# The attention stage of a fused attention and two-MLP kernel, rebuilt around pairs of heads

## The chip, the cores and the metric

The kernel runs on one core of one Trainium2 chip. The metric is device microseconds of that core for one execution, median of several runs, lower is better. Engines are named as in the profile: PE (matrix multiply, with PEld for its weight loads), DVE (vector), ACT (scalar), POOL (GpSimd) and SP (which here only issues DMAs).

## The reference, cut to what matters

Three stages follow one another. `q`, `k`, `v` are 2 x 8 x 768 x 64 (batch, head, token, dimension), so there are 16 heads; all arithmetic is float32.

```python
q_bits = (np.einsum('bhsd,dk->bhsk', q, proj) > 0)      # 6 hash bits for each token
k_bits = (np.einsum('bhsd,dk->bhsk', k, proj) > 0)
q_bucket, k_bucket = q_bits @ powers, k_bits @ powers   # bucket numbers 0..63
mask = q_bucket[:, :, :, None] == k_bucket[:, :, None, :]
scores = np.where(mask, q @ k.T / 8, -1e9)
attn = np.exp(scores - max(scores)); attn /= attn.sum() + 1e-9
x = attn @ v                                            # then heads side by side: 1536 x 512
x = (silu(x @ w_gate) * (x @ w_val)) @ w_out            # first MLP, 512 -> 1536 -> 512
h = x @ w_in; out = (max(h, 0) + alpha * min(h, 0)) @ w2_out   # second MLP, 512 -> 2048 -> 512
```

## The kernel before

Everything runs on one core: first the attention of all 16 heads, then the two MLPs for each of the two batches. Every float32 number that goes into a matmul is split into a rounded part (`_hi`) and the rest (`_lo`), and a product is the sum of two or three matmuls of such parts.

**Heads and steps.** A head is worked in six steps `t`, one for each 128 query rows. In a step PE transposes 128 x 768 probabilities (`transposes`, L876) into two units `P` of a ring of three PSUM banks, computes the scores of the tile two steps on (`scores`, L929 and L932, into two further pairs of banks), and does a third of the product with v for an earlier group of three tiles (`values`, L959). DVE takes the row maximum of new scores (`row_max`, L683), makes from it the scale and bias of the exponential (`row_bias`, L693 and L694), and subtracts the rounded part from each transposed unit (`prob_lo`, L673). ACT does the exponential with its row sums (`exps`, L490) and rounds each unit out of PSUM (`read_unit`, L483). Both DVE and ACT read every `P` unit, ACT first, before PE may use the bank again.

**Other work, put into given steps.** The table `PREP` (L53) says in which step PE prepares a later head. `q`, `k` and `l` units transpose the already split parts of q and k (18 transposes a head), `bq` and `bk` units multiply by the hash projection (8 matmuls with 76 output rows or 64 input rows), and DVE turns them into bits (L713, L716). An `R` unit spreads the inverse row sums over a bank so that DVE can scale the product (`x_full`, L737), after the two halves of a product have been added (`move_part` L500 on ACT, `x_sum` L724 on DVE). All this is for one head at a time: outputs of the two heads of a pair go to one half of the 128 partitions each.

**The other engines.** POOL splits q, k and v before they are transposed (`cut`, L347 and L350), copies the rounded q (`q_top`, L389) and makes `x_lo` (L403). SP loads the raw tensors of a head and waits until an earlier head is split. Heads 0 (first five steps) and 12 to 15 are written out, the heads between run in one loop over pairs on each engine (`Fori`). The order on each engine is the order of the code; engines meet at semaphores.

The MLPs begin with `up` (L1021) on PE; its first half-step needs batch 0 of the attention alone, its second waits for all heads.

Of the kernel before, what the change touches and what calls it, by code (L numbers as in the profile page):

```python
# [3 lines left out]

# [15 lines left out]
P = 128  # L20
# [16 lines left out]
FIRST = GROUP + 2  # L37
# [17 lines left out]
PREP_FIRST = [(kind, hf, 0) for kind in ("q", "k", "l", "bq", "bk") for hf in range(2)] + \  # L55
             [(kind, hf, 1) for t in (4, 5) for kind, hf, ahead in PREP[t]]


def ring_plan():


    units = [(kind, hd, hf) for kind, hf, hd in PREP_FIRST]
    for hd in range(HEADS):
        for t in range(NT):
            units += [("P", hd, t, 0), ("P", hd, t, 1)]
            units += [(kind, hd + ahead, hf) for kind, hf, ahead in PREP[t] if hd + ahead < HEADS]
            if hd > 0 and t in (0, GROUP):
                units += [("R", hd - 1, t // GROUP)]
    return units + [("R", HEADS - 1, 0), ("R", HEADS - 1, 1)]
# [3 lines left out]
LOOPS = PAIRS - 2  # L73
UNIT_AT = {u: n for n, u in enumerate(UNITS)}
READ_BY_ACT = ("P", "q", "k", "l")
READ_BY_DVE = ("P", "bq", "bk", "R")


def units_read(by, upto):

    return sum(u[0] in by for u in UNITS[:upto + 1])


def per_head(i, j, count):

    if isinstance(i, int):
        return count(2 * i + j)
    a, b = count(2 + j), count(4 + j)
    assert all(count(2 * n + j) == a + (n - 1) * (b - a) for n in range(LOOPS)), "not a line"
    return i * (b - a) + (2 * a - b)  # L90


def exists(i, j):

    return not isinstance(i, int) or 2 * i + j < HEADS


def moe_attention_kernel(nc, q, k, v, proj, w_gate, w_val, w_out, w2_in, w2_out, alpha, out):

    q_d, k_d, v_d = (x.rearrange("b h (p t) d -> (b h) p (t d)", p=P) for x in (q, k, v))  # L100
# [6 lines left out]
    with ctx:  # L107
# [6 lines left out]

# [11 lines left out]
        raw = sb("raw", [P, 2, 3, NT * D], stack=att)  # L126
        split = sb("split", [P, 2, 2, NT, 2 * D], f32r, att)
        ksplit = sb("ksplit", [P, 2, NT, 3 * D], f32r, att)
        pr_raw = sb("pr_raw", [P, 76], stack=att)
        pr_hi = sb("pr_hi", [P, 76], f32r, att)  # L130
        pr_lo = sb("pr_lo", [P, 76], f32r, att)
        pr_hl = sb("pr_hl", [P, 76], f32r, att)
        thr = sb("thr", [P, 1], stack=att)
        qa = sb("qa", [P, 2, S], f32r, att)
        qb = sb("qb", [P, 2, S], f32r, att)
        ka = sb("ka", [P, 2, S], f32r, att)
        kb = sb("kb", [P, 2, S], f32r, att)
# [23 lines left out]

        const_in = sem("const_in")
        alpha_in = sem("alpha_in")
        const_ok = sem("const_ok")
        pool_step = sem("pool_step")
        pool_turn = sem("pool_turn")
        raw_in = [sem(f"raw_in{n}") for n in range(2)]
        qk_split = sem("qk_split")
        v_split = sem("v_split")
        split_hi = sem("split_hi")  # L170
# [3 lines left out]
        qb_top = sem("qb_top")  # L174
# [5 lines left out]
        inv_ok = sem("inv_ok")  # L180
        av_ok = sem("av_ok")
# [28 lines left out]
        def bank(i, j, kind, *rest):  # L210

            if isinstance(i, int):
                return RING0 + UNIT_AT[(kind, 2 * i + j) + rest] % RING
            found = {UNIT_AT[(kind, 2 * n + j) + rest] % RING for n in range(1, LOOPS)}
            assert len(found) == 1
            return RING0 + found.pop()

        def own(j):

            return (slice(0, D), slice(D, P)) if j % 2 == 0 else (slice(D, P), slice(0, D))  # L220
# [3 lines left out]

        @block.sync
        def _(sp):
            def load_head(i, j):
                slot = j % 2
                hd = 2 * i + j
                if not (isinstance(hd, int) and hd < 2):  # L230

                    sp.wait_ge(qk_split, hd - 1)
                    sp.wait_ge(v_split, hd - 1)
                for n, src in enumerate((q_d, k_d, v_d)):
                    sp.dma_start(raw[:, slot, n, :], src[hd]).then_inc(raw_in[slot], 16)
# [30 lines left out]

            sp.dma_start(pr_raw[0:D, D:D + BITS], proj).then_inc(const_in, 16)
            sp.dma_start(pr_raw[D:P, D:D + BITS], proj).then_inc(const_in, 16)
            load_head(0, 0)
            load_head(0, 1)  # L270
            up(0, 0, 0)
            up(0, 1, 1)
            sp.dma_start(alpha_c[:, :], alpha.rearrange("(f p) -> p f", p=P),
                         allow_slow_non_contiguous=True).then_inc(alpha_in, 16)
            with sp.Fori(1, PAIRS) as i:
                load_head(i, 0)
                load_head(i, 1)
# [26 lines left out]

        @block.gpsimd
        def _(pool):
            steps = [0]

            def step(ins):
# [4 lines left out]


            nc.gpsimd.memset(ident[:, :], 0.0)
            nc.gpsimd.memset(thr[:, :], 0.0)
            step(nc.gpsimd.memset(pr_hi[:, :].bitcast(fp32), 0.0))
            nc.gpsimd.memset(pr_lo[:, :].bitcast(fp32), 0.0)
            nc.gpsimd.affine_select(out=ident[:, :], in_=ident[:, :], compare_op=ALU.not_equal, fill=1.0,  # L320
                                    base=0, pattern=[[-1, P]], channel_multiplier=1)
            step(nc.gpsimd.affine_select(out=thr[:, :], in_=thr[:, :], compare_op=ALU.is_ge, fill=TINY,
                                         base=D + BITS - 1, pattern=[[0, 1]], channel_multiplier=-1))
            pool.wait_ge(const_in, 32)
            pos, negc = slice(D, D + BITS), slice(D + BITS, D + 2 * BITS)
            step(nc.gpsimd.tensor_scalar(pr_raw[:, negc], pr_raw[:, pos], -1.0, 1.0, ALU.mult, ALU.mult))
            both = slice(D, D + 2 * BITS)
            step(nc.gpsimd.tensor_copy(pr_hi[:, both], pr_raw[:, both]))
            step(nc.gpsimd.tensor_tensor(pr_lo[:, both], pr_raw[:, both], pr_hi[:, both].bitcast(fp32), ALU.subtract))
            step(nc.gpsimd.tensor_copy(pr_hl[0:D, :], pr_hi[0:D, :].bitcast(fp32)))  # L330
            nc.gpsimd.tensor_copy(pr_hl[D:P, :], pr_lo[D:P, :].bitcast(fp32)).then_inc(const_ok, 1)

            pool.wait_ge(const_ok, 1)

            pool.sem_inc(xlo_ok, 2)

            pool.sem_inc(slo_ok, 2)

            def settle():


                pool.sem_inc(pool_turn, 1)

# [803 lines left out]
```

## Time and profile before

| | |
|---|---|
| device time, median of 3 runs | 910.92 us (910.84 to 911.0) |
| span of the profiled execution | 913.1 us |
| PE busy | 876.2 us (96%) |
| DVE busy | 580.6 us (64%) |
| ACT busy | 430.5 us (47%) |
| POOL busy | 351.0 us (38%) |
| DMA | 48.53 MB, mean 53 GB/s |

The profiled span is 2.2 us above the median of the runs. Busy shares are averages over two very different stages, attention and MLPs, so the table alone doesn't say what limits either; PE's busy time is also modelled, since matmuls overlap, and the spacing of weight loads tells more.

### The profile page before, as it was taken

What the parts mean: (1) busy time and instruction counts of PE and PEld (TensorE: products, weight loads), DVE (VectorE), ACT (ScalarE), POOL (GpSimd) and SP (SyncE); (2) the same over time, 40 slices, a digit from 0 to 9 for tenths busy, and PEclk for the clock granted to TensorE, in tenths of its full rate; (3) what the DMA queues carried; (4) which work ended last, traced back from release to release, by engine and by line L of the source; (5) the groups of instructions that cost most, each with busy time, mean ns of one, the idle gap of its engine ahead of it and who ended that gap; (6) DMA issues with size and microseconds to landing.
All of it is one profiled execution on the core that took longest, in us unless ns stands there. A gap on an engine that the chain in (4) does not pass through costs nothing.

```text
span 913.1 us, 15071 instructions
## 1 busy us (share of the span) xinstructions
PE 876.2 (96%) x4928; PEld 796.4 (87%) x4928; DVE 580.6 (64%) x950; ACT 430.5 (47%) x769; POOL 351.0 (38%) x289
## 2 busy tenths in 40 slices
PE   5899999999999989999999999999999999999998
PEld 3778777777877879999999998999999999889987
DVE  1799999999999977888303434434888700544333
ACT  2678777887877864434222222224344322222222
POOL 5533344433344213455533322333545543323321
PEclk9999999999999999999999999999999999999999
DMA  4000000100002001211122212214122112222111
GB/s 124 27 27 27 26 26 26 52 26 26 26 26 73 1 1 46 69 48 56 53 64 77 67 63 69 69 34 156 52 69 63 51 53 75 70 69 64 51 57 69
DMA packets 70853, 48.53 MB, mean 53 GB/s; under 512 B 5552, under 2 KB 65456, under 8 KB 70832
## 3 DMA queue, kind: packets, MB, share of 16 engines
q1 hardware_dynamic: 70832, 48.26, 17.4%
q8 instruction: 12, 0.20, 0.1%
q14 instruction: 9, 0.07, 0.0%
HBM read 45.10 MB, written 3.15 MB: 53 GB/s over the span
## 4 chain that ended last, share of the span: by engine, by line
PE 85%; DVE 9%; issue 4%; ACT 1%; DMA 0%; POOL 0%; SPq 0%; DVEq 0%; ACTq 0%; POOLq 0%
PE psum L1009 21%; PE psum L1011 21%; PE psum L1010 21%; PE psum L876 9%; PE psum L959 6%; DVE negmax L683 3%; DVE pt_lo L673 2%; PE psum L929 2%; PE psum L932 2%; DVE o_sum L724 1%; PE psum L899 1%; PE psum L943 1%; ACT pt_hi L483 1%; PE psum L898 1%; DVE rbias L694 1%
## 5 line engine op out<-in xcount | busy, mean ns | idle before, releaser
L413 POOL TENSOR_TENSOR w_lo<-w_raw,w_hi 128x1024 fp32r<-128x1024 f32 x74 | 177.6, 2400 | 275.3 <-ACT w_hi L517 275.3
L1009 PE MATMUL psum<-x_hi,w_hi 128*128 128x384 f32 x640 | 214.7, 335 | 1.7 <-DVE gf L829 1.7
L1011 PE MATMUL psum<-x_hi,w_lo 128*128 128x384 f32 x640 | 214.2, 335 | 0.0
L1010 PE MATMUL psum<-x_lo,w_hi 128*128 128x384 f32 x640 | 213.9, 334 | 0.0
L517 ACT ACTIVATE w_hi<-w_raw 128x1024 fp32r<-128x1024 f32 x74 | 78.3, 1060 | 173.3 <-PE psum L1011 173.2
L800 DVE RECIPROCAL expg<-expg 128x768 f32<-128x768 f32 x24 | 118.9, 4953 | 40.2 <-ACT expg L576 40.2
L1009 PEld LDWEIGHTS psum<-x_hi,w_hi 128*128 128x128 f32 x640 | 120.1, 188 | 4.4 <-issue 2.3
L1010 PEld LDWEIGHTS psum<-x_lo,w_hi 128*128 128x128 f32 x640 | 120.2, 188 | 1.3
L1011 PEld LDWEIGHTS psum<-x_hi,w_lo 128*128 128x128 f32 x640 | 120.1, 188 | 0.0
L827 DVE TENSOR_SCALAR neg<-psum,alpha_c 128x384 f32<-128x384 f32 x64 | 39.3, 614 | 103.7 <-PE psum L1011 103.7
L483 ACT ACTIVATE pt_hi<-psum 128x384 fp32r<-128x384 f32 x192 | 83.8, 489 | 43.1 <-PE psum L876 42.6
L673 DVE TENSOR_TENSOR pt_lo<-psum,pt_hi 128x384 fp32r<-128x384 f32 x192 | 97.6, 549 | 10.0 <-ACT pt_hi L483 8.1
L490 ACT ACTIVATE prob<-psum,rbias,rscale 128x768 f32<-128x768 f32 x96 | 95.6, 996 | 12.5 <-DVE rbias L694 12.0
L403 POOL TENSOR_TENSOR x_lo<-xf,x_hi 64x384 f32 (+1 forms) x32 | 32.1, 1003 | 168.7 <-ACT x_hi L506 168.7
L599 ACT ACTIVATE g_hi<-gf 128x384 fp32r<-128x384 f32 x64 | 33.6, 525 | 131.1 <-DVE gf L829 131.1
L876 PE MATMUL psum<-ident,prob 128*128 128x128 f32 x576 | 87.2, 285 | 5.4 <-ACT prob L490 5.1
L683 DVE TENSOR_REDUCE negmax<-psum 128x1 f32<-128x768 f32 x96 | 90.7, 945 | 1.0 <-PE psum L932 1.0
L876 PEld LDWEIGHTS psum<-ident,prob 128*128 128x128 f32 x576 | 63.1, 142 | 23.8 <-ACT prob L490 8.2
L959 PE MATMUL psum<-pt_hi,split 128*128 128x384 f32 x192 | 68.0, 354 | 15.6 <-DVE o_sum L724 14.8
L1011 PE MATMUL psum<-w_hi,g_lo 128*128 128x512 f32 x192 | 75.7, 394 | 0.0
L1009 PE MATMUL psum<-w_hi,g_hi 128*128 128x512 f32 x192 | 75.6, 394 | 0.0
L1010 PE MATMUL psum<-w_lo,g_hi 128*128 128x512 f32 x192 | 75.6, 394 | 0.0
(78 smaller groups left out, 1470.9 us busy)
## 6 DMA issues: line engine op xcount, KB each, us to landing
w_raw<-moe_w_in SPq DMA_DIRECT2D x30, 256.0 KB, 2.7
w_raw<-moe_w_out SPq DMA_DIRECT2D x30, 256.0 KB, 2.8
w_raw<-moe_w_gate SPq DMA_DIRECT2D x24, 256.0 KB, 3.0
w_raw<-moe_w_val SPq DMA_DIRECT2D x24, 256.0 KB, 3.3
w_raw<-moe_w_out SPq DMA_DIRECT2D x32, 192.0 KB, 2.6
raw<-q SPq DMA_DIRECT2D x16, 192.0 KB, 2.4
raw<-k SPq DMA_DIRECT2D x16, 192.0 KB, 2.5
raw<-v SPq DMA_DIRECT2D x16, 192.0 KB, 3.1
```

Source lines behind the costliest of these rows:

```text
L413: nc.gpsimd.tensor_tensor(w_lo[:, slot, :], w_raw[:, slot, :], w_hi[:, slot, :].bitcast(fp32), ALU.subtract).then_inc(wlo_ok, 1)
L483: nc.scalar.activation(dst, src, ACT.Copy, scale=scale).then_inc(ring_act, 1)
L490: nc.scalar.activation(prob[:, t % 2, :].rearrange("p (h n) -> p h n", h=2), psum[:, SCORE_BANKS[t % 2]:SCORE_BANKS[t % 2] + 2, 0:HALF], A ...
L517: nc.scalar.activation(w_hi[:, slot, :], w_raw[:, slot, :], ACT.Copy).then_inc(whi_ok, 1)
L673: nc.vector.tensor_tensor(pt_lo[:, t // GROUP, ks, cols], u.rearrange("p (k n) -> p k n", k=3), pt_hi[:, t // GROUP, ks, cols].bitcast(fp3 ...
L683: nc.vector.tensor_reduce(negmax[:, u:u + 1], psum[:, s0:s0 + 2, 0:HALF], AX.XY, ALU.max, negate=True).then_inc(max_ok, 1)
L800: nc.vector.reciprocal(expg[:, s], expg[:, s]).then_inc(silu_step, 1)
L876: ins = nc.tensor.transpose(u[:, n * P:n * P + P], tile, ident[:, :])
L959: ins = nc.tensor.matmul(psum[:, OUT_BANK, 0:HALF], split[:, j % 2, 1, kt, :], part[:, g, kt, :], start=kt == 0 and part is pt_hi, stop=kt ...
L1009: nc.tensor.matmul(dst, ah, bh, start=first and n == 0, stop=False)
L1010: nc.tensor.matmul(dst, ah, bl, start=False, stop=False)
L1011: ins = nc.tensor.matmul(dst, al, bh, start=False, stop=last and n == len(pairs) - 1)
```

## The change

The attention is written anew; the MLP code stays, apart from one wait at its start.

- **Pairs.** q and k of two heads are loaded side by side (`load_q`, `load_k`), transposed raw (`turned`, 12 transposes for a pair where there were 36), copied to `tq`, `tk` by ACT, and split after that on POOL (`q_cut`, `k_cut`).
- **Placing.** SP moves the split halves by DMA from one SBUF tensor to the partitions of each head's operands: six moves of 64 x 768 for each head and two of 12 x 768 for its bits (`place`), into three slots.
- **Hash.** One projection serves both heads and both of q and k (`projections`, 6 matmuls of 128 x 384 for each half of the tokens), one DVE operation a half makes the bits (`hash_bits`, L675).
- **Inverses.** The twelve row sums of a pair are inverted at once (`row_inverse`), widened on POOL (`widen`) and transposed (`spread_inverse`), and `x_full` scales both heads in one operation. POOL makes both `x_hi` and `x_lo` (`x_cut`).
- **Scale and bias** come from one DVE operation on two columns (`row_bias`, L657).
- **Order.** In a step PE now does scores, then transposes, then values, then the extra units of `EXTRAS`; DVE puts the two halves of `prob_lo` to either side of the bias. All 96 steps are written out.

```diff
-PREP = {4: (("q", 0, 2), ("q", 1, 2)), 5: (("k", 0, 2), ("k", 1, 2), ("bq", 0, 2), ("bq", 1, 2)),
-        0: (("l", 0, 1), ("l", 1, 1)), 1: (("bk", 0, 1),), 2: (("bk", 1, 1),), 3: ()}
+EXTRAS = {0: (("q", 0, 1), ("q", 1, 1)), 1: (("k", 0, 1), ("k", 1, 1)),
+          3: (("R", 0, -1),), 4: (("R", 1, -1),), 5: (("b", 0, 1),), 6: (("b", 1, 1),)}
...
+            def move(dst, src, slot):
+                sp.dma_start(dst.bitcast(fp32), src.bitcast(fp32)).then_inc(head_in[slot], 16)
+            def place_q(hd):
+                slot, rows = hd % SLOTS, head_rows(hd)
+                sp.wait_ge(q_split, hd // 2 + 1)
+                if hd >= SLOTS:
+                    sp.wait_ge(scored, NT * (hd - SLOTS + 1))
+                move(qa[0:D, slot, :], tq_hi[rows, :], slot)
+                move(qa[D:P, slot, :], tq_lo[rows, :], slot)
+                move(qb[0:D, slot, :], tq_hi[rows, :], slot)
...
+            def place_bits(p):
+                sp.wait_ge(ring_dve, units_done(ON_DVE, ("b", p, 1)))
+                for hd in (2 * p, 2 * p + 1):
+                    slot, at = hd % SLOTS, hd % 2 * 32
+                    move(qb[D:D + 2 * BITS, slot, :], bits[at:at + 2 * BITS, :], slot)
+                    move(kb[D:D + 2 * BITS, slot, :], bits[D + at:D + at + 2 * BITS, :], slot)
+            def place(p):
+                for hd in (2 * p, 2 * p + 1):
+                    place_q(hd)
+                    place_k(hd)
+                place_bits(p)
...
+            for p in range(1, PAIRS):
+                if p + 1 < PAIRS:
+                    load_q(p + 1)
+                    load_k(p + 1)
+                place(p)
+                if p + 1 < PAIRS:
+                    load_v(p + 1)
...
+            for p in range(PAIRS):            # POOL
+                if p + 1 < PAIRS:
+                    q_cut(p + 1)
+                if p > 0:
+                    widen(p - 1)
+                if p + 1 < PAIRS:
+                    k_cut(p + 1)
+                    v_cut(p + 1)
+                if p > 0:
+                    for hf in range(2):
+                        x_cut(p - 1, hf)
...
+            for g in range(TILES):            # ACT
+                if g + 1 < TILES:
+                    exps(g + 1)
+                if g % GROUP == GROUP - 1 and g >= 2 * GROUP - 1:
+                    move_part(g // GROUP - 1)
+                read_unit(("P", g, 0))
+                read_unit(("P", g, 1))
+                for unit in extras(g):
+                    if unit[0] in ON_ACT:
+                        read_unit(unit)
...
-                nc.vector.tensor_scalar(rscale[:, u:u + 1], m, -MASKED * SCALE / 2, None, ALU.is_lt)
-                nc.vector.scalar_tensor_tensor(rbias[:, u:u + 1], m, -MASKED * SCALE / 2, m, ALU.is_lt,
-                                               ALU.mult).then_inc(bias_ok, 1)
+                nc.vector.scalar_tensor_tensor(rbias[:, u, :], negmax[:, u, 0:1].to_broadcast([P, 2]),
+                                               -MASKED * SCALE / 2, negmax[:, u, :], ALU.is_lt,
+                                               ALU.mult).then_inc(bias_ok, 1)
...
+                nc.tensor.matmul(u, pr_hi[:, 0, :], tq_hi[:, cols], start=True, stop=False)
+                nc.tensor.matmul(u, pr_hi[:, 0, :], tq_lo[:, cols], start=False, stop=False)
+                nc.tensor.matmul(u, pr_lo[:, 0, :], tq_hi[:, cols], start=False, stop=False)
+                pe.wait_ge(k_split, p + 1)
...
+            for g in range(TILES):            # PE
+                if g + 2 < TILES:
+                    scores(g + 2)
+                pe.wait_ge(exp_ok, g + 1)
+                for hf in range(2):
+                    u = open_unit(("P", g, hf))
+                    transposes(u, [prob[:, g % 2, t_cols(n)] for n in range(3 * hf, 3 * hf + 3)])
+                if g >= GROUP:
+                    values(g // GROUP - 1, g % GROUP)
+                for unit in extras(g):
+                    other_unit(unit)
```

PE before, in the loop: the step `t` = 5 of a head, with the k units (`ksplit`) and the q projections of the head after next.

```order
L876 MATMUL psum<-ident,prob 128x128 x3
L929 MATMUL psum<-ka,qa 128x384 x2
L932 MATMUL psum<-kb,qb 128x384 x2
L959 MATMUL psum<-pt_hi,split 128x384
L959 MATMUL psum<-pt_lo,split 128x384
L876 MATMUL psum<-ident,ksplit 128x128 x3
L898 MATMUL psum<-qa,pr_hi 76x384
L899 MATMUL psum<-qa,pr_lo 76x384
```

PE after: the step `s` = 5 of a pair, with one projection unit `b` (first 384 tokens of both heads, q and k).

```order
L895 MATMUL psum<-ka,qa 128x384 x2
L898 MATMUL psum<-kb,qb 128x384 x2
L849 MATMUL psum<-ident,prob 128x128 x6
L919 MATMUL psum<-pt_hi,vs 128x384
L919 MATMUL psum<-pt_lo,vs 128x384
L869 MATMUL psum<-tq_hi,pr_hi 128x384
L870 MATMUL psum<-tq_lo,pr_hi 128x384
L871 MATMUL psum<-tq_hi,pr_lo 128x384
L873 MATMUL psum<-tk_hi,pr_hi 128x384
L874 MATMUL psum<-tk_lo,pr_hi 128x384
L875 MATMUL psum<-tk_hi,pr_lo 128x384
```

The scores have moved ahead of the transposes, and the narrow projections of one head (four in this step, four in others) have become six full ones that serve two heads. Lines that only repeat are left out of both.

DVE before: the step `t` = 0, with the sums, the inverse and the scaling of an earlier group.

```order
L724 TENSOR_TENSOR o_sum<-psum,o_part 64x384
L673 TENSOR_TENSOR pt_lo<-psum,pt_hi 128x3x128
L683 TENSOR_REDUCE negmax<-psum 128x1
L702 TENSOR_SCALAR rinv<-rsum 128x3
L693 TENSOR_SCALAR rscale<-negmax 128x1
L694 SCALAR_TENSOR_TENSOR rbias<-negmax 128x1
L707 RECIPROCAL rinv<-rinv 128x3
L737 TENSOR_TENSOR xf<-psum,o_sum 64x384
```

DVE after: the steps 4 and 5, the fullest of a pair.

```order
L649 TENSOR_REDUCE negmax<-psum 128x1
L642 TENSOR_TENSOR pt_lo<-psum,pt_hi 128x3x128
L657 SCALAR_TENSOR_TENSOR rbias<-negmax 128x2
L694 TENSOR_TENSOR xf<-psum,o_sum 128x384
L642 TENSOR_TENSOR pt_lo<-psum,pt_hi 128x3x128
L649 TENSOR_REDUCE negmax<-psum 128x1
L642 TENSOR_TENSOR pt_lo<-psum,pt_hi 128x3x128
L657 SCALAR_TENSOR_TENSOR rbias<-negmax 128x2
L694 TENSOR_TENSOR xf<-psum,o_sum 128x384
L683 TENSOR_TENSOR o_sum<-psum,o_part 64x384
L642 TENSOR_TENSOR pt_lo<-psum,pt_hi 128x3x128
```

`rscale` is gone, `rinv` has moved to one step of twelve, `xf` covers 128 partitions, and the maximum stands ahead of the second half of the step before.

SP after, for one head of a pair and the bits of both; SP before issued three loads here.

```order
L255 DMA qa<-tq_hi 64x768
L255 DMA qa<-tq_lo 64x768
L255 DMA qb<-tq_hi 64x768
L255 DMA ka<-tk_hi 64x768 x2
L255 DMA kb<-tk_lo 64x768
L255 DMA qb<-bits 12x768
L255 DMA kb<-bits 12x768
```

The moves stand between the loads of later pairs, all on one queue and in this order.

## Rows read from the trace of the kernel before

**Rows 1.** Busy time of each engine in stretches: us, PE, PEld, DVE, ACT, POOL, PEclk, DMA.

```profile
26.30:332.50 306.20, 287.07 (x1778) 240.66 (x1778) 284.73 (x654) 243.39 (x528) 119.24 (x161) 1.00 0.10 29
...
147.36:186.70 39.34, 37.25 (x232) 31.02 (x232) 36.76 (x85) 31.23 (x69) 15.87 (x22) 1.00 0.10 30
265.42:304.93 39.51, 37.20 (x233) 31.06 (x233) 36.80 (x85) 31.32 (x69) 15.86 (x22) 1.00 0.14 42
338.90:913.10 574.20, 568.99 (x3075) 540.69 (x3073) 287.62 (x280) 177.53 (x224) 218.16 (x97) 1.00 0.21 64
```

**Rows 2.** Timeline of PE's weight loads, one head: start, length, line, operation, [idle before].

```profile
149.22 0.69 PEld L876 LDWEIGHTS psum<-ident,prob 128*128 128x128 f32 x6 [0.16 <-ACT kb L483]
149.88 0.30 PEld L929 LDWEIGHTS psum<-ka,qa 128*128 128x128 f32 x2
...
150.52 0.19 PEld L959 LDWEIGHTS psum<-pt_hi,split 128*128 128x128 f32 x1
...
151.23 0.14 PEld L902 LDWEIGHTS psum<-ka,pr_hl 128*76 128x76 f32 x1
...
151.99 0.64 PEld L876 LDWEIGHTS psum<-ident,prob 128*128 128x128 f32 x6 [0.19 <-issue]
...
154.71 0.64 PEld L876 LDWEIGHTS psum<-ident,prob 128*128 128x128 f32 x6 [0.19 <-DVE pt_lo L673]
...
156.99 0.19 PEld L959 LDWEIGHTS psum<-pt_hi,split 128*128 128x128 f32 x1 [1.03 <-DVE o_sum L724]
...
158.02 0.69 PEld L876 LDWEIGHTS psum<-ident,prob 128*128 128x128 f32 x6
...
160.02 0.80 PEld L876 LDWEIGHTS psum<-ident,split 128*128 128x128 f32 x6
161.07 0.31 PEld L876 LDWEIGHTS psum<-ident,prob 128*128 128x128 f32 x3 [0.26 <-DVE pt_lo L673]
...
165.31 0.64 PEld L876 LDWEIGHTS psum<-ident,prob 128*128 128x128 f32 x6 [0.18 <-issue]
...
168.78 0.69 PEld L876 LDWEIGHTS psum<-ident,prob 128*128 128x128 f32 x6 [0.16 <-ACT kb L483]
```

**Rows 3.** Timeline of DVE in a step with no extra work.

```profile
317.27 1.02 DVE L673 TENSOR_TENSOR pt_lo<-psum,pt_hi 128x384 fp32r<-128x384 f32 x2
318.21 0.94 DVE L683 TENSOR_REDUCE negmax<-psum 128x1 f32<-128x768 f32 x1
319.19 0.15 DVE L693 TENSOR_SCALAR rscale<-negmax 128x1 f32<-128x1 f32 x1
```

**Rows 4.** Groups by line in the first 330 us: busy us, mean ns, idle before.

```profile
L483 ACT ACTIVATE pt_hi<-psum 128x384 fp32r<-128x384 f32 x188 | 82.1, 489 | 42.1 <-PE psum L876 41.6
...
L350 POOL TENSOR_TENSOR split<-raw,split 128x384 fp32r<-128x384 f32 x32 | 32.1, 1003 | 2.7
...
L713 DVE TENSOR_SCALAR qb<-psum,thr 12x384 fp32r<-12x384 f32 x32 | 19.7, 615 | 27.2 <-PE psum L899 26.8
...
L724 DVE TENSOR_TENSOR o_sum<-psum,o_part 64x384 f32<-64x384 f32 x30 | 16.6, 554 | 0.9
L347 POOL TENSOR_SCALAR split<-raw 128x384 fp32r<-128x384 f32 x32 | 16.4, 514 | 13.6 <-DVE o_sum L724 9.2 <-PE psum L932 2.3 <-DMA raw<-v 2.1
...
L707 DVE RECIPROCAL rinv<-rinv 128x3 f32<-128x3 f32 x30 | 5.1, 169 | 0.0
```

**Rows 5.** Timeline of the start: first loads, first split, first transposes, first exponential.

```profile
3.10 0.43 SPq L235 DMA_DIRECT2D raw<-v  x1
...
6.90 0.51 POOL L347 TENSOR_SCALAR split<-raw 128x384 fp32r<-128x384 f32 x1 [2.05 <-DMA raw<-v]
...
10.63 1.14 PEld L876 LDWEIGHTS psum<-ident,split 128*128 128x128 f32 x6 [10.63 <-issue]
...
26.29 0.99 ACT L490 ACTIVATE prob<-psum,rbias,rscale 128x768 f32<-128x768 f32 x1 [4.24 <-DVE rbias L694]
```

**Rows 6.** DMA issues: count, KB each, median us from issue to landing.

```profile
raw<-q SPq DMA_DIRECT2D x16, 192.0 KB, 2.4
...
alpha_c<-moe_alpha SPq DMA_DIRECT2D x1, 8.0 KB, 6.1
```

More of the change, by code:

```diff
@@ L76 @@
[L76 to L95, printed above, removed]
+ON_ACT = ("P", "q", "k")
+ON_DVE = ("P", "b", "R")
@@ L208, in moe_attention_kernel, with bank, head_rows, other_rows @@
         stored = sem("stored")
[L210 to L220, printed above, removed]
+        HEAD_IN = 8 * 16
+        X_DONE = 2 * PAIRS
+        def bank(unit):
+            return RING0 + UNIT_AT[unit] % RING
+        def head_rows(hd):
+            return slice(hd % 2 * D, hd % 2 * D + D)
+        def other_rows(hd):
+            return head_rows(hd + 1)
+        def half(hf):
+            return slice(hf * HALF, hf * HALF + HALF)
+        def t_cols(t):
+            return slice(t * P, t * P + P)
         block = ctx.enter_context(nc.Block())
@@ L324, in _ @@
[L324 to L330, printed above, removed]
@@ L567, in gate_exp @@
+            move_part(GROUPS - 1)
+            act.wait_ge(xlo_ok, X_DONE)
             def gate_exp(b, i, s):
@@ new lines, in _ @@
+            dve.wait_ge(first_hi, 1)
+            nc.vector.tensor_tensor(tk_lo[:, :], tk[:, :], tk_hi[:, :].bitcast(fp32), ALU.subtract).then_inc(k_split, 1)
+            for unit in FIRST_UNITS:
+                other_unit(unit)
+            for g in range(2):
+                row_max(g)
+                row_bias(g)
+            for g in range(TILES):
+                if g + 2 < TILES:
+                    row_max(g + 2)
+                if g > 0:
+                    prob_lo(g - 1, 1)
+                if g + 2 < TILES:
+                    row_bias(g + 2)
+                if g > 0:
+                    for unit in extras(g - 1):
+                        other_unit(unit)
+                if g % STEPS == 1 and g > STEPS:
+                    row_inverse(g // STEPS - 1)
+                if g % GROUP == GROUP - 1 and g >= 2 * GROUP - 1:
+                    x_sum(g // GROUP - 1)
+                prob_lo(g, 0)
@@ L793, in _ @@
+            prob_lo(TILES - 1, 1)
+            row_inverse(PAIRS - 1)
+            x_sum(GROUPS - 1)
+            for unit in LAST_UNITS:
+                other_unit(unit)
+            dve.wait_ge(xlo_ok, X_DONE)
             dve.wait_ge(alpha_in, 16)
@@ L957, in values @@
                 for kt in range(2 * third, 2 * third + 2):
                     for part in (pt_hi, pt_lo):
-                        ins = nc.tensor.matmul(psum[:, OUT_BANK, 0:HALF], split[:, j % 2, 1, kt, :],
-                                               part[:, g, kt, :], start=kt == 0 and part is pt_hi,
+                        ins = nc.tensor.matmul(psum[:, OUT_BANK, 0:HALF], vs[:, hd // 2 % 2, hd % 2, kt, :],
+                                               part[:, n % 2, kt, :], start=kt == 0 and part is pt_hi,
@@ L1002, in _ @@
             for third in range(3):
-                values(PAIRS - 1, 1, 1, third)
-            spread_inverse(PAIRS - 1, 1, 1)
+                values(GROUPS - 1, third)
+            for unit in LAST_UNITS:
+                other_unit(unit)
             def product(dst, pairs, first, last):
```

679 lines of the change are left out of this document (289 added, 390 removed).

## The prediction, made before the changed kernel ran

> **What bounds the kernel now.** I read the stretches first, because the page's shares mix two stages. From the first exponential (26.3) to the last (332.5) lie 95 attention steps in 306.2 us; from 338.9 on the MLPs take 574.2 us [rows 1]. In the MLPs PE's weight loads alone are busy 540.7 of 574.2 us, and the change leaves that code as it is: this part I keep. In the attention two engines are nearly full at once: of a pair's 39.34 us PE shows 37.25 and DVE 36.76, ACT 31.2, POOL 15.9, and the DMA share is 0.10 [rows 1]. So 39.34 / 12 = 3.28 us a step is what the change must lower.
>
> Next I read one head on PE's weight loads, because their spacing is PE's real pace [rows 2]. The transposes start the steps at 149.22, 151.99, 154.71, 158.02, 161.07, 165.31 and 168.78: steps of 2.77, 2.72, 3.31, 3.05, 4.24 and 3.47 us. The pieces are: transposes 0.66, scores 0.64, values 0.71, so **2.01 us of base**; a hash unit of two narrow matmuls 0.76 (151.23 to 151.99); six transposes of q or k 0.80. The 3.31 step has a hole of 1.03 in which PE waits for DVE's sum.
>
> Then DVE in a bare step [rows 3]: two `pt_lo` 0.94, the maximum 0.98, and two small operations of about 0.07 and 0.15, 2.14 us. Extras [rows 4]: 0.62 for a hash half, 0.55 for a sum or a scaling of the product, some 0.2 for an inverse of three columns.
>
> From these I can rebuild the measured head. I let each step last as long as the fuller of PE and DVE. Step 0: DVE 2.14 + 0.55 + 0.55 + 0.2 = 3.44. Steps 1 and 2: 2.14 + 0.62 = 2.76 on either engine. Step 3: DVE 3.44. Step 4: PE 2.01 + 0.80 = 2.81. Step 5: PE 2.01 + 0.75 + 4 x 0.33 = 4.1. Sum 19.3 us; measured 39.34 / 2 = 19.7. So **a step costs the larger of two engines, not the larger of two sums**, since DVE alone would be 17.9. I use the same rule for the new order.
>
> **The change part by part.**
> - **PE, base.** Same matmuls in another order: 2.01 us.
> - **PE, extras for a pair.** q and k: 6 transposes in step 0 and in step 1, 0.80 each, where a head alone had 18. Inverses: 3 transposes in steps 3 and 4, 0.40 each (half of six). Projections: 6 full matmuls in steps 5 and 6, at the spacing of values (0.71 / 4) 1.07 each. PE for a pair: 12 x 2.01 + 1.6 + 0.8 + 2.14 = 28.7 us.
> - **DVE, base.** One small operation is gone; the new one on two columns I take at 0.15, the row of `rscale` (bounds 0.07 and 0.3, 1.8 us a pair either way at most). Base 0.94 + 0.98 + 0.15 = 2.07.
> - **DVE, extras for a pair.** Sums 4 x 0.55 in steps 2, 5, 8, 11; scalings on 128 partitions 0.55 in steps 4 and 5 (as long as on 64: the length goes by columns, 615 ns on 12 rows against 549 to 554 on 64 or 128 [rows 4]); hash 0.62 in steps 6 and 7; one inverse of 12 columns in step 1, 0.3. DVE for a pair: 24.8 + 2.2 + 1.1 + 1.24 + 0.3 = 29.7 us.
> - **ACT** loses eight of its 0.49 copies a pair and four roundings of x of about that length: 31.2 - 12 x 0.49 = 25.3 us, covered by DVE.
> - **POOL** does 768 columns where it did 384, at 0.51 + 1.00 per 384 [rows 4]: q 3.0, k 3.0, v 6.1, widening 1.0, x 3.0, together 16.2 us for a pair. Nobody waits as long as `widen` is done before step 3: q is transposed at the end of step 0 (2.0 to 2.8 us), copied by ACT at about 3.7, split by 6.8, widened by 7.9, and step 3's transposes come at 8.2 + 2.0. Cover 2.3 us.
> - **Moves.** 16 DMAs a pair besides 5 loads. At 0.47 us an issue [rows 5] SP needs 9.9 us of some 32. The late ones are the bits: hash done on DVE in step 7 at about 22.8 us, two issues, landing 2.4 us after the second as the 192 KB loads do [rows 6], about 25.8; PE wants them in step 10 at 26.9. Cover 1.1 us. A move inside SBUF has no row. From below 1.9 us less than nothing is gained; from above, 3.8 us (the first loads, issued at 3.10, waited for until 6.90 [rows 5]) makes them 0.3 us late, and 6.1 (8 KB in single words [rows 6]) 2.6 us late, times 7 pairs, 18 us. I take 2.4, by the nearest size, hence no cost.
> - **Unrolling.** The stretch from 265 to 305 us lies, but for its first few us, in the written-out heads; it takes 39.51 us against 39.34 in the loop [rows 1]. So unrolling itself is worth nothing. The Trainium skill (Runtime: NRT & Kernel Launch, Instruction fetch mechanics) says that a taken branch can stall on fetching its target and that full unrolling is preferred; this trace doesn't agree, the looped pair is not the longer one, and I add no gain for it.
>
> By the rule the new steps are, 0 to 11: 2.81, 2.81 (PE, q and k), 2.62 (DVE, sum), 2.41 (PE), 2.62 (DVE), 3.17 (DVE, sum and scaling), 3.08 (PE), 2.69 (DVE), 2.62, 2.07, 2.07, 2.62: **31.6 us a pair, 2.63 a step**. On the old head the rule was 2% low; I don't add that, since DVE's halves of `prob_lo` now stand apart and neighbouring steps can lend each other time down to DVE's 29.7. 95 x 2.63 = 250.1, against 306.2: **-56.1**.
>
> **Start.** Before, the first exponential is at 26.29 [rows 5]. Now: q issued by 1.4, landed 3.8 later, 5.2; six transposes and two copies, 2.1, 7.3; POOL's split 3.0, 10.3; twelve projection matmuls at the slow pace (six weight loads take 1.14 at 10.63 us against 0.64 to 0.69 later, half of 2.4 GHz's pace though the granted clock reads 1.00 [rows 2, 5]), about 4, and the bits 0.6, 15; SP has meanwhile issued 12 moves from 10.4 to 16.0, two issues for the bits and 2.4 to land, 19; scores, maximum, bias about 3: 22. **-4.3** (bounds 0 and -7, from landings of 6.1 and 2.4). PE then has to work up from the slow clock inside the first steps, where q and k of the next pair come too: **+2**. The tail has three more transposes ahead of `up` (0.4) and a widening that the last values hide: **+0.5**.
>
> Sum: -56.1 - 4.3 + 2 + 0.5 = -57.9 on a span of 913.1, 855.2; the runs' median lies 2.2 below the span: **853 us**.
>
> **The rivals.**
> - **DVE runs full** and steps lend freely: 29.7 a pair, 2.475 a step, 235 us, another 15 off: 838. For it: the last head before, with no preparation in it, has DVE without a gap in the bare step [rows 3]. Against: the head above came out at the step rule.
> - **ACT's queue.** In steps 2, 5, 8, 11 `move_part` waits on ACT for the last values of the same step, and the rounding of the new transposes is queued behind it; `x_sum` and `prob_lo` on DVE follow, then PE's bank. If 0.6 of the old 1.03 hole [rows 2] stays in each of the four: 34 a pair, 2.83 a step, 269 us: 872.
> - **Slower: the moves land late.** The bits are the last link of transposing, copying, splitting, projecting, thresholding and moving, all inside one pair. Every us beyond the cover costs 7 us, for seven pairs. To eat 57.9 us the bits must be 8.3 us late, so land 11.8 us after issue. Against it: 192 KB lands in 2.4, the longest row is 6.1, and the DMA share was 0.10 [rows 1, 6]. At the 6.1 the time is 871. The Trainium skill (DMA: Bandwidth & Descriptors, Rules for kernel authors) speaks against such moves: transfers under 64 KB are mostly overhead, and two to disjoint partition halves serialize. If each of the 16 moves took 2.4 one after another they would need 38 us, longer than the pair, and the kernel would be some 45 us above my forecast, near 900; the six first loads, issued 0.47 apart and landed together by 6.9, do not agree with that.
> - **Nothing is gained** because the loop from one exponential over scores, maximum and bias to the one two tiles later holds the pace: exponential 1.0, hand-overs 0.2, scores 1.0, maximum 0.95, a half of `prob_lo` 0.5, bias 0.15: 3.8 us for two steps, 1.9 a step. Far below 2.6, so it would have to be wrong by a factor.
>
> **How the numbers follow.** The step rule 0.55 (843 to 864); DVE full 0.17 (830 to 843); ACT's queue 0.20 (864 to 885); late moves 0.05, of which 0.03 beyond 911; nothing gained 0.03, of which 0.01 on either side of the 0.2% (1.8 us) that this kernel's runs can tell from no change, and 0.01 within. Range 832 to 880. Faster 0.95, same 0.01, slower 0.04.
>
> **What would show it.** Right: pairs of about 31.6 us; steps 5 and 6 the longest, 9 and 10 near 2.1; DVE and PE both above 90% in the stretch; no PE wait on the landing of bits; the MLPs at 574 us. Wrong: PE's scores of a head's first tile waiting for DMA; `pt_hi` waiting for PE after every `o_part`; the first exponential later than 26; granted clock or matmul spacing changed.

## The result, and the profile after

The changed kernel took **942.08 us** (938.52 to 942.3, 4 runs) beside 910.95 of the kernel before (910.84 to 911.0, 4 runs): a ratio of 1.0321 [1.0293, 1.035]. It is slower by some 31 us; predicted were 853 us, some 58 less than before.

The profiled execution spans 940.5 us. The span of the kernel before (913.1) is that of an execution some 4 us longer than its median, since everywhere else here a span lies 1.8 us below its time; so the spans differ by 27.4 us and the times by 31.1, and no run shows which stretch of [rows 1] holds the 4 us. By the stretches (us, then busy time of PE, PEld, DVE, ACT, POOL, granted clock, DMA share, GB/s):

```profile
30.03:357.12 327.09, 252.93 (x1515) 224.12 (x1514) 233.01 (x449) 203.32 (x436) 82.68 (x77) 0.95 0.35 79
70.25:113.32 43.07, 33.28 (x200) 29.30 (x199) 30.32 (x59) 26.08 (x56) 11.82 (x11) 0.96 0.37 87
113.32:155.35 42.03, 31.71 (x200) 27.79 (x199) 30.35 (x59) 26.08 (x57) 11.82 (x11) 1.00 0.38 89
366.24:940.50 574.26, 569.34 (x3074) 541.04 (x3073) 287.79 (x281) 176.55 (x222) 219.97 (x100) 1.00 0.21 64
```

Beside [rows 1] the first exponential is 3.7 us later (30.03), the 95 steps take 327.1 us in place of 306.2 (+20.9), the way from the last exponential to the MLPs is 2.7 longer, and the MLPs are as they were. That is +27.3 of the span's +27.4. A pair takes 42 to 43 us where it took 39.3.

The work did go down: in a pair DVE is busy for 30.35 us and not 36.76, ACT for 26.08 and not 31.23. But now no engine is near full. So the question is who waits for whom, not who works. The longest waits of PE, DVE and ACT from 70 to 326 us, some six pairs (total us, times, longest; POOL, which idles most, holds nobody up here):

```profile
...
PE psum L849 <- DVE pt_lo L642: 60.1, 65, 1.6
DVE negmax L649 <- PE psum L898: 52.4, 48, 2.5
...
ACT o_part L519 <- PE psum L919: 47.0, 24, 3.4
ACT pt_hi L488 <- PE psum L849: 41.4, 36, 1.7
...
PEld psum L849 <- ACT prob L506: 22.7, 12, 1.9
```

PE waits for DVE's lower parts, and DVE's row maximum waits for PE's scores: each waits for the other in turn. No wait on a DMA is in this stretch. One such turn, on PE's weight loads, then on DVE, then on ACT, in a step that transposes two q units (start, length, [idle before]):

```profile
160.34 0.31 PEld L849 LDWEIGHTS psum<-ident,raw_q 128*128 128x128 f32 x3 [0.47 <-issue]
160.88 0.31 PEld L849 LDWEIGHTS psum<-ident,raw_q 128*128 128x128 f32 x3 [0.23 <-issue]
161.16 0.30 PEld L895 LDWEIGHTS psum<-ka,qa 128*128 128x128 f32 x2
161.44 0.36 PEld L898 LDWEIGHTS psum<-kb,qb 76*128 76x128 f32 x2
163.70 0.64 PEld L849 LDWEIGHTS psum<-ident,prob 128*128 128x128 f32 x6 [1.90 <-ACT prob L506]
...
160.21 0.55 DVE L642 TENSOR_TENSOR pt_lo<-psum,pt_hi 128x384 fp32r<-128x384 f32 x1
162.16 0.96 DVE L649 TENSOR_REDUCE negmax<-psum 128x1 f32<-128x768 f32 x1 [1.41 <-PE psum L898]
163.04 0.55 DVE L642 TENSOR_TENSOR pt_lo<-psum,pt_hi 128x384 fp32r<-128x384 f32 x1
...
161.85 0.98 ACT L506 ACTIVATE prob<-psum,rbias 128x768 f32<-128x768 f32 x1
162.72 0.20 ACT L506 ACTIVATION_READ_ACCUMULATOR prob<-psum,rbias 128x1 f32 x1
```

Read it with the ring of three banks in hand. Step g takes, say, banks 0 and 1 for its two `P` units, the q units take 2 and 0, so the next `P` unit needs bank 1, which is free when DVE has made the second lower part of step g. In DVE's new order that part stands behind `row_max(g+3)`. Its scores, in PE's new order, come behind the q units. So DVE stands still for 1.41 us until 162.16, then takes the maximum, then at 163.04 the lower part, and PE stands still for 1.90 until 163.70. The wait bears ACT's name (`prob`), though that exponential was done by 162.9: the label names one of two semaphores. The lower part, from 163.04 to 163.59, ended just before PE went on, so it is the one that counted. Among the steps of [rows 2] the largest hole was 1.03.

### The profile page after: what moved, and what is told of

Its sections match the earlier page's. It is cut to its first block, busy times and chain, and to the rows that moved or that the text cites. A ratio compares the mean times of both kernels' runs of the same rounds, so it can differ in the third digit from the quotient of the medians.

```text
span 940.5 us, 13039 instructions
## 1 busy us (share of the span) xinstructions
PE 839.4 (89%) x4656; PEld 779.5 (83%) x4656; DVE 537.4 (57%) x764; ACT 388.9 (41%) x673; POOL 315.2 (34%) x190
## 3 DMA queue, kind: packets, MB, share of 16 engines
q1 hardware_dynamic: 99632, 68.32, 27.3%
## 4 chain that ended last, share of the span: by engine, by line
PE 83%; DVE 13%; ACT 1%; SPq 1%; issue 1%; DMA 1%
PE psum L959 20%; PE psum L961 20%; PE psum L960 20%; PE psum L849 8%; PE psum L919 6%; DVE negmax L649 6%; DVE pt_lo L642 4%; PE psum L895 3%; PE psum L898 3%; DVE o_sum L683 1%; ACT o_part L519 1%; SPq L255 1%; DVE tk_lo L737 0%; PE psum L869 0%; PE psum L875 0%
## 5 line engine op out<-in xcount | busy, mean ns | idle before, releaser
L849 PE MATMUL psum<-ident,prob 128*128 128x128 f32 x576 | 95.2, 288 | 69.6 <-DVE pt_lo L642 69.5
L849 PEld LDWEIGHTS psum<-ident,prob 128*128 128x128 f32 x576 | 69.7, 146 | 91.5 <-DVE pt_lo L642 59.6
L488 ACT ACTIVATE pt_hi<-psum 128x384 fp32r<-128x384 f32 x192 | 86.6, 493 | 55.4 <-PE psum L849 53.8
L642 DVE TENSOR_TENSOR pt_lo<-psum,pt_hi 128x384 fp32r<-128x384 f32 x192 | 104.7, 549 | 2.4 <-ACT pt_hi L488 1.8
L506 ACT ACTIVATE prob<-psum,rbias 128x768 f32<-128x768 f32 x96 | 95.2, 991 | 19.2 <-DVE rbias L657 19.2
L801 DVE TENSOR_SCALAR neg<-psum,alpha_c 128x384 f32<-128x384 f32 x64 | 39.3, 614 | 103.6 <-PE psum L961 103.6
L584 ACT ACTIVATE g_hi<-gf 128x384 fp32r<-128x384 f32 x64 | 33.6, 525 | 131.2 <-DVE gf L803 131.2
L919 PE MATMUL psum<-pt_hi,vs 128*128 128x384 f32 x192 | 75.2, 392 | 1.8 <-DVE pt_lo L642 1.8
L461 POOL TENSOR_TENSOR s_lo<-sf,s_hi 128x768 f32 x24 | 44.2, 1842 | 75.7 <-ACT s_hi L567 75.7
```

What stands on the lines that cost most here:

```text
L488: nc.scalar.activation(pt_hi[:, at // GROUP % 2, 3 * hf:3 * hf + 3, t_cols(t)], u.rearrange("p (k n) -> p k n", k=3), ACT.Copy).then_inc(r ...
L506: nc.scalar.activation(prob[:, g % 2, :].rearrange("p (h n) -> p h n", h=2), psum[:, s0:s0 + 2, 0:HALF], ACT.Exp, bias=rbias[:, u, 0:1], s ...
L642: nc.vector.tensor_tensor(pt_lo[part], u.rearrange("p (k n) -> p k n", k=3), pt_hi[part].bitcast(fp32), ALU.subtract).then_inc(ring_dve, 1)
L849: ins = nc.tensor.transpose(u[:, n * P:n * P + P], tile, ident[:, :])
L919: ins = nc.tensor.matmul(psum[:, OUT_BANK, 0:HALF], vs[:, hd // 2 % 2, hd % 2, kt, :], part[:, n % 2, kt, :], start=kt == 0 and part is pt_hi,
```

## The experiments

All are timed beside runs of the kernel before on the same chip (medians 911.2 to 911.9), and the ratios are to those. Differences from the changed kernel are from its 942.08 us above; two to five runs of one kernel lie within 0.2 to 4 us. Theory A: the loss is in the order of DVE's queue against the ring of banks, as just read. B: it is ScalarE's `move_part`, the rival of the prediction. C: the traffic of the moves slows the engines.

**The lower part first (A).** In DVE's queue:

```diff
-                if g + 2 < TILES:
-                    row_max(g + 2)
                 if g > 0:
                     prob_lo(g - 1, 1)
+                if g + 2 < TILES:
+                    row_max(g + 2)
```

> DVE subtracts the second half of the tile before (prob_lo(g-1, 1)) ahead of the new maximum, not behind it; nothing else changes. Theory A (bank order): in steps with extra units PE's next transposes need just the bank that this half frees, and the half stands behind a maximum of scores that PE has only then issued, so PE waits 1 to 1.9 us in six of twelve steps; then the pair falls from 42 to about 36 us and the time to about 895 (870 to 912). Theory B (ACT's queue: move_part holds up the new rounding): 942 within 4. Theory C (traffic of the moves on chip): 942 within 4.

Measured 903.83 us, 0.9902 [0.9872, 0.9933] of before: 38 us less than the change, by exchanging two neighbours on one queue. PE's waits for lower parts, from 70 to 300 us, again some six pairs, fall to half:

```profile
PE psum L849 <- DVE pt_lo L642: 29.9, 30, 1.9
```

**The copies and the sum last (B).** On ACT, and with the same exchange of `x_sum` and `prob_lo(g, 0)` on DVE:

```diff
-                if g % GROUP == GROUP - 1 and g >= 2 * GROUP - 1:
-                    move_part(g // GROUP - 1)
                 read_unit(("P", g, 0))
                 read_unit(("P", g, 1))
+                if g % GROUP == GROUP - 1 and g >= 2 * GROUP - 1:
+                    move_part(g // GROUP - 1)
```

> move_part on ACT goes behind the two roundings of the step, x_sum on DVE behind the first half of prob_lo; nothing else changes. Theory B: the four holes of about 0.95 us a pair, in which PE waits for pt_lo behind a sum, go; 8 x 4 x 0.95 = 30 us off, 912 (905 to 925). Theory A alone: these holes are not what sets the pair, 935 to 942. Theory C: 942 within 4.

Measured 932.11 us, 1.0206 [1.0161, 1.025]: 10 us less, between the cases. So B is real, but worth a third of the 30 us it was given.

**Both.**

> Both edits of the two kernels before. A and B both true and independent: the gains add, about 865 (850 to 885), pairs near 33 us. Only A: as the first alone, about 895. Only B: about 912. C: 942 within 4.

Measured 894.43 us, 0.9794 [0.9762, 0.9825]: 47.7 less, so the two nearly add up (38.3 + 10.0). The time is that of the case "only A", but by two smaller gains; the 850 to 885 of both was missed.

**Small moves (C).** From the third pair on each move carries 8 of 768 columns, so heads 4 to 15 work on operands that are mostly left over from other heads:

```diff
+                dst, src = dst[:, 0:cut_cols[0]], src[:, 0:cut_cols[0]]
                 sp.dma_start(dst.bitcast(fp32), src.bitcast(fp32)).then_inc(head_in[slot], 16)
```

> From the third pair on, each move carries 8 of 768 columns, so heads 4 to 15 work on mixed operands; same number of DMAs, a hundredth of their bytes. Theory C (the moves' bytes slow the engines or delay the operands): most of the loss of the later pairs goes, below 925. Theories A and B: the bytes are hidden, 938 to 942.

Measured 941.89 us, 1.0313 [1.0268, 1.0357]: no change. The DMA share did fall, and a pair at full clock (the one that follows on 112.60) is as long as the 42.03 us of the changed kernel at a share of 0.38:

```profile
112.60:154.60 42.00, 31.67 (x200) 27.76 (x199) 30.31 (x59) 26.09 (x56) 11.84 (x11) 1.00 0.13 30
```

The bytes of the moves cost nothing, and C falls.

**Extra units spread, one a step**, in the order as changed:

```diff
-EXTRAS = {0: (("q", 0, 1), ("q", 1, 1)), 1: (("k", 0, 1), ("k", 1, 1)),
+EXTRAS = {11: (("q", 0, 2),), 0: (("q", 1, 1),), 1: (("k", 0, 1),), 2: (("k", 1, 1),),
```

> The changed kernel with its extra units spread to at most one a step (one q unit two pairs ahead), all queue orders as they are. If the loss sits in banks that several units of one step take while their readers stand in DVE's queue: steps with one unit stall less, and the run falls by 15 to 30 us to 912 to 927. If the loss is the order of DVE's row maximum and second lower part by itself, which every step with any unit meets: within 8 us of 942. If the whole number of units counts and not their spread: no change at all.

Measured 933.63 us, 1.0239 [1.0204, 1.0274], a gain of 8.5: just past the bound of the case that every step with any unit is hit. In the trace 4.2 us of it lie in the first pair (35.99 for 40.22); a later pair at full clock takes 42.0 us as before. By the ring that is to be expected: with one unit a step, the first `P` unit after it finds a free bank, but the second still needs the one behind the row maximum. This run alone does not tell that from the third case, that only the number of units counts.

**The old order in the new kernel.** All of the change is kept, but PE transposes P ahead of the scores, ACT reads both `P` units ahead of the next exponential, and DVE does both lower parts ahead of the row maximum, as before. ACT's copy of the product goes to the end of its step and DVE's sum to the head of the next, as before too. On DVE, without the sum:

```diff
-                if g + 2 < TILES:
-                    row_max(g + 2)
-                if g > 0:
-                    prob_lo(g - 1, 1)
-                if g + 2 < TILES:
-                    row_bias(g + 2)
...
+                prob_lo(g, 0)
+                prob_lo(g, 1)
+                if g + 2 < TILES:
+                    row_max(g + 2)
+                    row_bias(g + 2)
```

> All of the change kept (pairs, raw turns, moves, shared projections, unrolled), but the order inside a step is that of the kernel before on PE, ScalarE and VectorE. If the written order is what lost the time: pairs of 33 to 36 us and 858 to 890 us, faster than before. If the pairing itself makes a longer chain (four turned units through three banks): pairs near 40 and 915 to 945.

Measured **872.55 us**, 0.9569 [0.9541, 0.9597]. So 69.5 us of the changed kernel's time is the written order. The rest of the change gains 39 us on the kernel before. A pair takes 33.35 us, and from 70 to 270 us no wait of PE for a lower part is left.

**Both edits and the spread.**

> The lower part ahead of the row maximum, ScalarE's copies and the sum last, and at most one extra unit a step. If what is left in the run with both order edits (894) is the steps with two or more units on three banks: pairs of 31 to 34 us in place of 36.9, exponentials' stretch 255 to 265, and 858 to 875 us. If what is left is a chain inside every step: within 6 us of 894.

Measured 884.53 us, 0.9702 [0.968, 0.9724]; pairs of 35.7 us (they took about 36.9). The spread is worth 10 here and not 19 to 36, so a part of what was left sits in the steps themselves.

**And the start.** SP issues the moves and bits of head 0, then of head 1, ahead of the loads of the second pair's keys:

```diff
             load_q(1)
+            place_first()
             load_k(1)
-            place(0)
             load_v(1)
```

> The run before with the moves of the first head issued ahead of the loads of the second pair's keys and values. If the late start (first exponential at 30 us) is the issue of these moves behind loads on SP's queue: first exponential near 27, 2 to 4 us less than the run before. If VectorE's slow splits beside POOL set it: within 1 us of it.

Measured 879.74 us, 0.9647 [0.9625, 0.9669]: 4.8 less, more than expected. The first exponential moves to 24.73 from 29.49. In the run before this one, and then in this one (lines shift by 9):

```profile
13.63 0.96 DVE L737 TENSOR_TENSOR tk_lo<-tk,tk_hi 128x768 fp32r<-128x768 f32 x1
17.93 0.68 DVE L675 TENSOR_SCALAR bits<-psum,thr,gain 128x384 fp32r<-128x384 f32 x1 [1.24 <-PE psum L875]
...
22.95 0.96 SPq L255 DMA_DIRECT2D qb<-bits  x1
...
26.62 1.01 PE L895 MATMUL psum<-ka,qa 128*128 128x384 f32 x2 [8.09 <-DMA kb<-bits]
```

```profile
13.55 0.96 DVE L746 TENSOR_TENSOR tk_lo<-tk,tk_hi 128x768 fp32r<-128x768 f32 x1
...
17.85 0.68 DVE L684 TENSOR_SCALAR bits<-psum,thr,gain 128x384 fp32r<-128x384 f32 x1 [1.24 <-PE psum L884]
...
18.56 0.89 SPq L255 DMA_DIRECT2D qb<-bits  x1
...
20.00 4.67 POOL L446 TENSOR_TENSOR w_lo<-w_raw,w_hi 128x1024 fp32r<-128x1024 f32 x2 [6.90 <-ACT w_hi L539]
...
21.82 1.01 PE L904 MATMUL psum<-ka,qa 128*128 128x384 f32 x2 [3.36 <-DMA kb<-bits]
```

The hash ends at the same time in both (18.61 and 18.53). The bits' move is issued 4.4 us earlier, right after the hash and not behind the second head's five moves, and the scores start 4.8 us earlier. So the 4.8 us are SP's queue, the first case of the expectation. VectorE's slow split, the second case, was gone before: in the changed kernel it ran beside POOL's two `w_lo`,

```profile
13.01 5.69 POOL L437 TENSOR_TENSOR w_lo<-w_raw,w_hi 128x1024 fp32r<-128x1024 f32 x2
...
13.49 2.98 DVE L737 TENSOR_TENSOR tk_lo<-tk,tk_hi 128x768 fp32r<-128x768 f32 x1
...
23.68 0.96 SPq L255 DMA_DIRECT2D qb<-bits  x1
```

while with the spread units `w_lo` comes only at 20 us. That made the split 2.0 us shorter and the first exponential at most 0.5 us earlier (29.49 and 30.05 in the two spread runs, 30.03 without), because the bits' move still stood in SP's queue.

**The exponential first, alone.** The run in the old order, with one edit on ACT:

```diff
+                if g + 1 < TILES:
+                    exps(g + 1)
                 read_unit(("P", g, 0))
                 read_unit(("P", g, 1))
-                if g + 1 < TILES:
-                    exps(g + 1)
```

> The run in the old order of the steps (872.6) with one thing as in the changed kernel: ScalarE's next exponential ahead of its two copies of the transposed probabilities. If a bare step of 2.48 us there is the chain of exponential, transposes and two copies, it falls to about 2.1 and the run by 8 to 15 us to 857 to 864. If TensorE's or VectorE's own work bounds the step: within 3 us of 872.6. If the copies' delay costs more in VectorE's lower parts than the exponential gains: 875 to 895.

Measured 964.67 us, 1.0581 [1.055, 1.0612]: 92 slower than without it, and further off than any of the three cases. The trace shows a closed chain, that is, a round of instructions each of which waits for the one before it, and the first for the last. On ACT and then on DVE:

```profile
195.09 0.99 ACT L506 ACTIVATE prob<-psum,rbias 128x768 f32<-128x768 f32 x1 [1.77 <-DVE rbias L657]
...
196.08 0.86 ACT L488 ACTIVATE pt_hi<-psum 128x384 fp32r<-128x384 f32 x2
...
198.71 0.99 ACT L506 ACTIVATE prob<-psum,rbias 128x768 f32<-128x768 f32 x1 [1.26 <-DVE rbias L657]
...
196.59 1.02 DVE L642 TENSOR_TENSOR pt_lo<-psum,pt_hi 128x384 fp32r<-128x384 f32 x2 [1.53 <-ACT pt_hi L488]
197.53 0.95 DVE L649 TENSOR_REDUCE negmax<-psum 128x1 f32<-128x768 f32 x1
198.51 0.16 DVE L657 SCALAR_TENSOR_TENSOR rbias<-negmax 128x2 f32<-128x2 f32 x1
```

Exponential to copy 0.99, to the lower parts 0.51, to the maximum 0.94, to the bias 0.98, to the next exponential 0.20: 3.62 us. 95 of these are 344 us, the stretch took 349. The copies wait behind an exponential that waits, through DVE's queue, for the copies of the step before.

**PE's order, alone.** The run with both edits, and on PE the transposes ahead of the scores, as in the kernel before:

```diff
-                if g + 2 < TILES:
-                    scores(g + 2)
                 pe.wait_ge(exp_ok, g + 1)
...
+                if g + 2 < TILES:
+                    scores(g + 2)
                 if g >= GROUP:
```

> The run with the lower part ahead of the row maximum and ScalarE's copies last (894.4), and TensorE's transposes ahead of the scores as in the kernel before. If TensorE's place for the scores is what is left of the written order: 872 to 880. If it is the place of the next exponential on ScalarE or of VectorE's extra work: within 6 us of 894.

Measured 956.13 us, 1.0487 [1.0455, 1.052]: 62 slower than without it, where 22 faster to 6 slower was expected. Here bare steps take 2.96, again a closed chain, now through PE (its weight loads, then DVE):

```profile
203.79 0.31 PEld L849 LDWEIGHTS psum<-ident,prob 128*128 128x128 f32 x3 [0.92 <-DVE pt_lo L642]
204.07 0.30 PEld L895 LDWEIGHTS psum<-ka,qa 128*128 128x128 f32 x2
204.35 0.36 PEld L898 LDWEIGHTS psum<-kb,qb 76*128 76x128 f32 x2
...
202.11 0.96 DVE L649 TENSOR_REDUCE negmax<-psum 128x1 f32<-128x768 f32 x1 [0.42 <-PE psum L898]
203.11 0.16 DVE L657 SCALAR_TENSOR_TENSOR rbias<-negmax 128x2 f32<-128x2 f32 x1
203.18 1.02 DVE L642 TENSOR_TENSOR pt_lo<-psum,pt_hi 128x384 fp32r<-128x384 f32 x2
205.07 0.96 DVE L649 TENSOR_REDUCE negmax<-psum 128x1 f32<-128x768 f32 x1 [0.88 <-PE psum L898]
```

Maximum at 202.11, lower part, transposes at 203.79 into its bank, scores behind them, next maximum at 205.07. This run and the one before it each set one engine's order from one kernel among the orders of another, and each is slower than both kernels that it mixes. So the 22 us between the run with both edits and the old order can't be shared out over single engines.

**The old order, spread, with the early start.**

> The run in the old order of the steps (872.6), with at most one extra unit a step and the first head's moves ahead of the second pair's loads. The start alone is worth 4.8 us as measured between two other runs, hence 868. If two extra units in a step still cost a bank there, another 3 to 10 us: 858 to 865. If not: 866 to 869.

Measured **859.54 us** (859.22 to 860.08), 0.943 [0.9409, 0.9451]: the fastest of all, faster than both kernels. Its stretch, one pair, and the page's clock row (PEclk by 40 slices):

```profile
23.88:276.76 252.88, 239.25 (x1522) 214.97 (x1521) 228.66 (x451) 202.41 (x438) 82.52 (x77) 0.99 0.48 108
120.64:152.85 32.21, 30.73 (x200) 27.80 (x199) 29.37 (x59) 25.92 (x57) 11.79 (x11) 1.00 0.51 115
```

```profile
PEclk9899999999999999999999999999999999999999
```

Of the 13 us that it gains on the old order, 6.1 come at the start (23.88 for 29.96) and 7.2 in the stretch (252.9 for 260.1).

**Between.** In the fastest version ACT's next exponential goes between the two `P` reads, and DVE's maximum and bias between the two lower parts. On DVE:

```diff
                 prob_lo(g, 0)
-                prob_lo(g, 1)
                 if g + 2 < TILES:
                     row_max(g + 2)
                     row_bias(g + 2)
+                prob_lo(g, 1)
```

> The fastest run so far (old order of the steps, spread units, first head's moves early; 859.5) with ScalarE's next exponential between its two copies and VectorE's row maximum and bias between its two lower parts. If a bare step of 2.48 us there is the chain of exponential, transposes and both copies, and the cycles through VectorE have room: bare steps near 2.1, pairs of 30 to 31 us in place of 32.2, 844 to 852 us. If the copy behind the exponential closes a cycle through VectorE as in the run with the exponential first: bare steps of 3 us or more and over 880. If TensorE's own work is the bound: within 3 us of 859.5.

Measured 868.92 us, 0.9542 [0.9529, 0.9555]: 9.4 slower, which none of the three cases had. The bare steps came out at 2.10 as the first case had it, but pairs took 33.6 us, since steps with another unit grew:

```profile
143.17 0.31 PEld L856 LDWEIGHTS psum<-ident,prob 128*128 128x128 f32 x3 [0.83 <-DVE pt_lo L651]
...
PE psum L856 <- DVE pt_lo L651: 15.2, 32, 0.6
```

The fastest run has no such wait of PE for a lower part. One extra unit and a second lower part behind the maximum: the wait of the changed kernel, put back by two moved instructions on DVE.

## Why the prediction was wrong

**The step that failed: "Same matmuls in another order: 2.01 us".** The prediction priced the new orders of PE, ACT and DVE at nothing, and held it an advantage that the halves of `prob_lo` stand apart, since so "neighbouring steps can lend each other time". That distance cost the larger part: the second half went behind the row maximum, and the bank that PE needs next went with it. The stretch was forecast at 250.1 us and 2 for the slow clock, and measured 327.1. Restoring the old order alone takes 67.0 of these 75 us away (260.1); 38.0 come from the one exchange on DVE (289.1).

**The step rule, "a step costs the larger of two engines",** had been fitted on a kernel whose orders matched. With the old order back it is still low, since the two engines are not all that a step needs: a bare step was to take 2.07 and takes 2.48. In the fastest run, on ACT and then on PE's weight loads:

```profile
142.93 1.00 ACT L515 ACTIVATE prob<-psum,rbias 128x768 f32<-128x768 f32 x1
...
144.66 0.87 ACT L497 ACTIVATE pt_hi<-psum 128x384 fp32r<-128x384 f32 x2 [0.64 <-PE psum L856]
145.41 1.00 ACT L515 ACTIVATE prob<-psum,rbias 128x768 f32<-128x768 f32 x1
...
144.07 0.64 PEld L856 LDWEIGHTS psum<-ident,prob 128*128 128x128 f32 x6 [0.53 <-ACT prob L515]
```

That is the exponential, PE's transposes behind it and ACT's two copies up to the next exponential: 1.14 + 0.59 + 0.75. With the exponential between the copies it fell to 2.10. Worked out for the order and units of each run, the rule gives 30.8 us a pair for the old order (measured 33.35) and 30.9 for the fastest run (32.2). That the fastest run's stretch of 252.9 is so near the forecast's 252.1 is therefore luck: the rule was too low, and the spread of the units, which the prediction did not have, made up for it.

**The engine sums were right.** DVE 29.7 predicted and 30.35 measured for a pair, ACT 25.3 and 26.08. POOL's 16.2 was too high, 11.8: v of a pair has 768 columns, 2.7 us and not 6.1, and each split of 768 columns takes 0.83 + 1.81, not twice the 0.51 + 1.00 of [rows 4].

**Nothing is gained** was the rival with the right kind of argument, a closed chain, and the wrong chain. It followed the data (exponential, scores, maximum, bias: 1.9 a step) and left out who stands in whose queue and who frees whose bank. In the changed kernel bare steps do run at 1.75 to 2.15 us; the steps around extra units take about 3 to 6 us. The prediction gave 0.04 to slower, 0.03 of it to late moves and 0.01 to that other chain, and none to the queues' order.

**ACT's queue** was real but is the smaller part: 10.0 us alone, 9.4 beside the exchange on DVE. **The moves** were never late in the steady state, and their bytes cost nothing. The Trainium skill (DMA: Bandwidth & Descriptors, Rules for kernel authors) says that transfers under 64 KB are mostly overhead and that two to disjoint partition halves serialize. The fastest run does a pair with all 16 moves in 32.2 us, so the trace does not agree with the 38 us at which the prediction priced that; only the four moves of bits, 36 KB each, are under that size. **Unrolling** at nothing stays untested, since no run loops the new code.

**The start** was forecast at 22 and came at 30.0. SP's issues of moves take 0.6 to 0.96 us here, not 0.47; the second pair's loads stand ahead of them; DVE's splits of k, which the sum left out, take 2.17 and 2.98 us. With the issues in the early order the first exponential comes at 24 to 25. **The tail** was 2.7 and not 0.5, of small weight. The 2.2 us by which the sum put the median below the span belonged to that one execution of the kernel before; the changed kernel's median lies 1.6 us above its span.

**The clock** had a small part. Behind the first pair, pairs with a granted 0.96 took 42.8 to 43.4 us and those with 1.00 took 42.0; the same 200 weight loads were busy 29.30 and 27.79 us. So about 1 us in some of the pairs is its price, and the 42.0 us at full clock are not its doing; the fastest run shows 0.99 over the stretch. The 2 us that the prediction gave the first steps can't be read off: the granted clock was 0.67 from 30 to 40 us and 0.52 from 40 to 50, but no run separates what that cost.

## What to carry to other kernels

When a change reorders engine queues, walk each buffer that is reused: which instruction frees it, what stands ahead of that instruction on its queue, and whether any of these waits for the engine that wants the buffer. The length of such a closed chain, added up from rows, bounds the step, however idle every engine is: 3.62 us of a 3.61 us step in the run with the exponential first. The Trainium skill (Perfetto Trace Analysis, Optimization Strategy) says that a gap that repeats can mean too few PSUM buffers. Here the same three banks, with two instructions exchanged on one queue, gave back 38 us; what a fourth bank would have given, no run shows.

## What the hardware showed that was not expected

- VectorE's SBUF-to-SBUF split of 128x768 takes 0.96 us with GpSimd idle and 2.98 us beside its `w_lo`, and GpSimd's two `w_lo` take 5.69 in place of 4.67 (the rows of the start above). The Trainium skill (Trainium Architecture — The Big Picture, What this means for kernel authors) says that of the engines only these two contend, for a shared port pair, as an exclusive lock. The rows agree that both lose time, and what GpSimd loses, 1.02 us, is about the 0.96 of VectorE's split. The lower parts that read PSUM, 549 ns, were no longer than before.
- The moves' bytes beside the attention slowed no engine that a row would show: at a DMA share of 0.38 a pair had DVE busy for 30.35 us and ACT for 26.08, at 0.13, with the same order and units, 30.31 and 26.09.
